# Attention, experts and a gated MLP on one core: the gate h*sigmoid(h) as one ScalarE function

## The edit

ScalarE evaluates the function `Silu` on the tile in place and signals the store. The sigmoid buffers, their semaphores and the multiplications on GpSimd and VectorE are gone; the function evaluated ahead of the stage on a single element per partition is `Silu` too. GpSimd keeps its other work (`scale` and `lo_w`) in the same order. The removed declarations of buffers and semaphores are left out below.

```diff
-            def sig_23(m, i):
+            def silu_23(m, i):
 
                 act.wait_ge(c23_done, m + 1)
-                if past(m, 1):
-                    act.wait_ge(g23_done, m)
-                act.activation(sg23, h23[i % 2], ACT.Sigmoid).then_inc(sig23_done, 1)
-
-            def sig_01(m, i):
+                act.activation(h23[i % 2], h23[i % 2], ACT.Silu).then_inc(g23_done, 1)
+
+            def silu_01(m, i):
 
                 act.wait_ge(c01_done, m + 1)
-                if past(m, 1):
-                    act.wait_ge(g01_done, m)
-                act.activation(sg01, h01[i % 2], ACT.Sigmoid).then_inc(sig01_done, 1)
+                act.activation(h01[i % 2], h01[i % 2], ACT.Silu).then_inc(g01_done, 1)
...
-            act.activation(act_warm, act_warm, ACT.Sigmoid)
+            act.activation(act_warm, act_warm, ACT.Silu)
...
-            def gate_23(m, i):
-
-                dve.wait_ge(sig23_done, m + 1)
-                dve.tensor_tensor(h23[i % 2], h23[i % 2], sg23, ALU.mult).then_inc(g23_done, 1)
...
-                    if past(m, 1) and not past(g, 1):
-                        gate_23(m - 1, (i - 1) % NPR)
...
-            def gate_01(m):
-
-                pool.wait_ge(sig01_done, m + 1)
-                h = h01[m % 2]
-                pool.tensor_tensor(h, h, sg01, ALU.mult).then_inc(g01_done, 1)
-
-            def gate_23(m):
-
-                pool.wait_ge(sig23_done, m + 1)
-                h = h23[m % 2]
-                pool.tensor_tensor(h, h, sg23, ALU.mult).then_inc(g23_done, 1)
...
-            for m in range(7, NPR * (NGRP - 1)):
-                if m % NPR in (1, 5) and 2 * (m // NPR) + 3 + m % NPR // 4 < 2 * NGRP:
-                    for j in range(2):
-                        scale(2 * (m // NPR) + 3 + m % NPR // 4, j)
-                gate_23(m)
-                gate_01(m)
-            for m in range(NPR * (NGRP - 1), NPR * NGRP):
-                gate_23(m)
-                gate_01(m)
+            for u in range(5, 2 * NGRP):
+                for j in range(2):
+                    scale(u, j)
```

More of the change, by code:

```diff
@@ L223, in attention_moe_mlp @@
         cb = y.put("cb", [P, 4, HW], F32)
-        sg01, sg23 = y.put("sg01", [P, 2 * HW], F32), y.put("sg23", [P, 2 * HW], F32)
         o = Shelf(nc, base, 16 * WLEN, SLOT * NPR)
@@ L327, in attention_moe_mlp @@
         first_kept, u_step, c23_done, c01_done = sem("first_kept"), sem("u_step"), sem("c23_done"), sem("c01_done")
-        sig01_done, sig23_done, g01_done, g23_done = (
-            sem("sig01_done"), sem("sig23_done"), sem("g01_done"), sem("g23_done"))
+        g01_done, g23_done = sem("g01_done"), sem("g23_done")
         g01_out = [sem(f"g01_out{n}") for n in range(2)]
@@ L1364, in group @@
                         keep_p1(m)
-                        sig_23(m - 1, (i - 1) % NPR)
+                        silu_23(m - 1, (i - 1) % NPR)
                     else:
                         if past(m, 1):
-                            sig_23(m - 1, (i - 1) % NPR)
+                            silu_23(m - 1, (i - 1) % NPR)
                         keep_p1(m)
                     if past(m, 1):
-                        sig_01(m - 1, (i - 1) % NPR)
+                        silu_01(m - 1, (i - 1) % NPR)
                     if not past(g, 1) and i == 1:
@@ L1430, in _ @@
             hi_w(1, 6)
-            sig_23(m_last, NPR - 1)
+            silu_23(m_last, NPR - 1)
             hi_w(1, 7)
-            sig_01(m_last, NPR - 1)
+            silu_01(m_last, NPR - 1)
             hi_g_plain(1, 0)
@@ L2260, in _ @@
             scale(3, 0)
-            gate_01(0)
             lo_w(0, 6)
-            gate_01(1)
             scale(3, 1)
-            gate_01(2)
             lo_w(0, 7)
-            for m in range(3, 7):
-                if m == 6:
-                    for j in range(2):
-                        scale(4, j)
-                gate_01(m)
-            lo_w(1, 0)
-            for m in range(7, NPR * (NGRP - 1)):
-                if m % NPR in (1, 5) and 2 * (m // NPR) + 3 + m % NPR // 4 < 2 * NGRP:
-                    for j in range(2):
-                        scale(2 * (m // NPR) + 3 + m % NPR // 4, j)
-                gate_23(m)
-                gate_01(m)
-            for m in range(NPR * (NGRP - 1), NPR * NGRP):
-                gate_23(m)
-                gate_01(m)
+            for j in range(2):
+                scale(4, j)
+            lo_w(1, 0)
+            for u in range(5, 2 * NGRP):
+                for j in range(2):
+                    scale(u, j)
             pool.wait_ge(tok_done, 1)
```

## The program it belongs to

```python
# attention: 8 batches, 8 heads, 576 tokens, 32 packed queries, head size 64
p_packed = sm_attn(p, k, v)
x = sm_attn(q, p_packed, p_packed)            # -> 4608 tokens x 512
# experts: each token goes to one of 8 (512 -> 1024 -> 512, relu)
for e in range(8):
    mask = expert_idx == e
    out[mask] = gate_w[mask, None] * (np.maximum(x[mask] @ w1[e], 0) @ w2[e])
# gated MLP: w_in 512 x 2048, w_out 2048 x 512
h = x @ w_in
g = h * (1.0 / (1.0 + np.exp(-h)))
return g @ w_out
```

## Where the time went without the edit

| what | before |
|---|---|
| median time of 3 runs (lowest to highest) | 1422.21 us (1419.89 to 1422.25) |
| the profiled execution: time; span | 1420.47 us; 1418.7 us |
| mean granted TensorE clock | 0.993 |
| TensorE busy (weight loads) | 1379.6 us, 97% (1244.4 us, 88%) |
| VectorE, ScalarE, GpSimd busy | 976.5, 460.7, 662.3 us (69%, 32%, 47%) |

### One profiled run, no edit

How to read it: one execution, slowest core, us unless ns; L and a number is a source line. 1 busy time by engine, 2 the same in 40 slices (tenths; PEclk the granted TensorE clock), 3 DMA queues, 4 the chain that set the end, 5 groups by cost and what they waited for, 6 DMA issues and landing times. The chain is left out here.

```text
span 1418.7 us, 27706 instructions
## 1 busy us (share of the span) xinstructions
PE 1379.6 (97%) x9507; PEld 1244.4 (88%) x9508; DVE 976.5 (69%) x1410; ACT 460.7 (32%) x681; POOL 662.3 (47%) x519
## 2 busy tenths in 40 slices
PE   8999999999999999999999999999989999999996
PEld 4676788778888888887999999999989999999996
DVE  4888665545555555576987777777897777777773
ACT  3887400330001120113433333434452333333331
POOL 1466707797702871508676767776521101110111
PEclk9999999999999999999999999999999999999998
DMA  9994764986623762545554555454763333433330
GB/s 350 365 354 151 258 166 110 251 263 167 211 70 104 215 214 69 136 91 177 154 141 115 139 134 133 114 138 120 260 219 131 131 127 130 140 126 129 122 119 30
DMA packets 296475, 233.22 MB, mean 164 GB/s; under 512 B 173656, under 2 KB 256984, under 8 KB 288864
## 3 DMA queue, kind: packets, MB, share of 16 engines
q1 hardware_dynamic: 261424, 154.88, 37.8%
q10 hardware_dynamic: 26736, 58.65, 12.5%
q0 software_dynamic: 8256, 18.96, 3.6%
HBM read 145.01 MB, written 87.42 MB: 164 GB/s over the span
## 5 line engine op out<-in xcount | busy, mean ns | idle before, releaser
L862 PE MATMUL ps<-wf,xf 128*128 128x256 f32 x3024 | 366.0, 284 | 4.2 <-DVE xf L1941 4.1
L862 PEld LDWEIGHTS ps<-wf,xf 128*128 128x128 f32 x3024 | 365.5, 193 | 4.6 <-ACT cb L1398 4.2
L862 PE MATMUL ps<-xf,wf 128*128 128x256 f32 x2646 | 319.4, 283 | 0.1
L862 PEld LDWEIGHTS ps<-xf,wf 128*128 128x128 f32 x2646 | 318.3, 192 | 0.4 <-ACT cb L1343 0.3
L862 PE MATMUL ps<-weights,xT 128*128 (+1 forms) x1008 | 241.8, 394 | 4.8 <-POOL weights L2083 2.5
L862 PE MATMUL ps<-weights,hT 128*128 (+1 forms) x1032 | 241.5, 390 | 2.7 <-DVE hT L1822 1.5
L862 PEld LDWEIGHTS ps<-weights,hT 128*128 128x128 f32 x1032 | 193.5, 188 | 43.6 <-issue 3.5
L862 PEld LDWEIGHTS ps<-weights,xT 128*128 128x128 f32 x1008 | 185.8, 188 | 44.2 <-issue 7.4
L2249 POOL DMA_INDIRECT out<-o_sb,tok_u x36 | 39.4, 1095 | 316.8 <-DVE o_sb L1991 266.5
L2083 POOL TENSOR_TENSOR weights<-stage,weights 128x1024 fp32r<-128x1024 f32 x56 | 132.5, 2398 | 110.5 <-ACT weights L1231 110.5
L1231 ACT CAST weights<-stage 128x1024 fp32r<-128x1024 f32 x56 | 58.0, 1052 | 370.5 <-PE ps L862 191.4
(11 more groups left out here) (233 smaller groups left out, 1716.9 us busy)
## 6 DMA issues: line engine op xcount, KB each, us to landing
g_rows<-h SPq DMA_DIRECT2D x144, 256.0 KB, 2.6
raw<-g_rows SPq DMA_DIRECT2D x36, 1024.0 KB, 4.9
stage<-w ACTq DMA_DIRECT2D x53, 512.0 KB, 4.3
w_forms<-fm ACTq DMA_DIRECT2D x16, 896.0 KB, 5.0
y_rows<-y_sb SPq DMA_DIRECT2D x43, 256.0 KB, 3.5
x_in<-x_rows SPq DMA_DIRECT2D x164, 64.0 KB
wf_f<-w_forms SPq DMA_DIRECT2D x11, 896.0 KB, 5.9
q_sb<-qT SPq DMA_DIRECT2D x8, 1152.0 KB, 10.0
```

The lines of the kernel that those rows point to most:

```text
L862: mm = pe.matmul(o, left(a_), right(b_), start=first and n == 0, stop=last and n == 2)
```

## Expected

TensorE was taken to set the pace, with gain only at the hand-over to the output product: 2.5 us of chain plus 2.5 us of clock, 5.0 us, would give 1417.2; predicted a little above, 1417.8 us, range 1414.5 to 1421.8.

## Timing with the edit

The edit saved 0.51% of the run time.

The changed kernel takes 1414.89 us (median of 8 runs, 1411.41 to 1416.81), the kernel before 1421.99 us in the same comparison. The ratio is 0.9949, 95% interval 0.9934 to 0.9965: about 7 us less. The profiled executions took 1413.06 and 1420.47 us; their spans, 1411.2 and 1418.7 us, are 7.5 us apart.

The account below looks back on a forecast made before the run.

Parts of the forecast that it names:

- the bulk of the gates: While the hidden layer is gated, TensorE is busy all the time, so taking multiplications off GpSimd gains nothing there.
- the new function costs what the sigmoid did: On ScalarE, the new function was expected to last about as long as the sigmoid.
- The feared exchange of tables: Two ScalarE table exchanges inside the hand-over chain, each at most 3.12 us, ending near 1426 us; chance of slower 0.07.
- The chain's three terms: At the hand-over to the output product, three links involving GpSimd shorten by 2.5 us together, out of 4.05 us TensorE idleness.
- The 1.1 us: Last weight subtraction before the output product, 3.12 us beside the last gate, expected about 2.0 alone: 1.1 us less.
- the 0.6: The sum that opens the hand-over chain takes 1.23 us against 0.60 for the next: 0.6 us less.
- The 0.8 us: VectorE's 0.80 us wait for the last weight's cast goes, as gated tiles are ready about 2 us sooner for SyncE.
- The half clock: After the hand-over pause TensorE's clock is 0.50 from 1059 to 1065 us; a shorter pause avoiding it saves 2.5 us.
- the forecast 1.5 us: TensorE idleness expected to remain at the hand-over to the output product, some 1.5 us of the 4.05.

## Review

### Why the prediction was right, and where it was short

**The outcome.** The forecast was 1417.8 us with a range of 1414.5 to 1421.8, and faster by over 0.2% as the likeliest; 1414.89 us was measured, at the low edge of the range, 0.5% faster. The direction and the place were right. The gain was forecast at about 4.4 us and is about 7; the range held by 0.4 us, which is in part luck, since a term of 2.6 us was left out of the sum.

**The main cause.** The gain is GpSimd's multiplications no longer slowing VectorE in the last of nine groups. VectorE works there without a gap, but for 0.6 us behind two casts, from 1006 us until TensorE takes up the second block of the output product, and that chain went from 53.00 to 48.40 us. TensorE's pause at its end went from 4.05 to 0.20 us. With multiplications of two scratch tiles put back in that group, which nothing waited for, it was 53.50 us long and the kernel took 1419.8 us (ratio to the kernel before 0.9997). With the stores of that group held back by fills with zeros instead, it was 49.91 us long, and the 1.51 us more stood beside two waits of VectorE, 0.73 and 0.87 us, that the kernel before does not have. Why the two engines' operations grow longer side by side no run shows; the traces show which did: a VectorE sum of two parts of `raw`, 0.69 us in the changed kernel, took 1.78 beside a multiplication, and a multiplication of 1.30 us took 3.07 beside a weight subtraction. Beside GpSimd's fills with zeros, which read nothing, a subtraction took 2.03 us, where it takes 2.02 with GpSimd idle. A sum that reads PSUM (`h<-ps,cb`) took 0.69 us at 1036.36 us beside the multiplication of 1036.34 to 1037.64 us, and the 72 of its line took 691 to 694 ns in the whole kernel before. In one pair the engine that began first lost nothing: the subtraction of 1028.82 us kept its 2.02 us, and the multiplication of 1029.98 us took 2.02 in place of 1.30.

**That the bulk of the gates buys nothing** was right. Between 850 and 900 us TensorE runs 419 matmuls with and without them. With the old gates in the last group alone, and the new function for the other eight, the kernel took 1419.47 us, ratio 0.9994.

**That the new function costs what the sigmoid did** was right: 633 ns against 632. The feared exchange of tables between it and the casts did not come. Each of the two traces has five instructions `ACT_TABLE_LOAD` on ScalarE, of 1.28 us each (the forecast took an exchange at up to 3.12). The last of them starts at 650.81 us before and at 651.00 us after, ahead of the first gated tile (677 us), and none follows. A weight cast of the last group takes 1688 ns in the changed kernel and 1687 before, and casts follow the function without idle time (at 1005.97 us behind a function of 0.62 us that starts at 1005.45).

**The chain's three terms, 1.1 + 0.8 + 0.6 = 2.5 us,** were too small, and this is the step that failed. The 1.1 us were to come from the last weight subtraction, the 0.6 from the sums that open the hand-over, and both held: the three last subtractions became 1.62 us shorter (1.1 of it in the last, 0.5 in the first), the sums 0.53. The 0.8 us, read as a wait for the last weight's cast, was none. VectorE's second of these subtractions lasted from 1047.36 to 1049.37 us; the chain view drops one instruction's tail there and writes "issue". The cast had ended at 1048.44. VectorE and ScalarE of the kernel before:

```profile
1047.36 2.01 DVE L1910 TENSOR_TENSOR wf<-wf_f,wf 128x1792 fp32r<-128x1792 f32 x1
```

```profile
1046.74 1.70 ACT L1309 CAST wf<-wf_f 128x1792 fp32r<-128x1792 f32 x1 [2.55 <-DMA wf_f<-w_forms]
```

SyncE did issue that load earlier (1034.11 in place of 1038.29 us), and the cast began at 1042.31 in place of 1046.74, but VectorE was not yet there to need it.

What was missing is what VectorE brought along from earlier in the group. The forecast took up the chain where the chain view does, near 1036 us. But the first sums of the group, 30 us earlier, took 4.05 us in place of 2.53, and the first two weight subtractions 4.98 in place of 3.87. These 2.6 us were still there at the hand-over. In the changed kernel with 2.78 us of other work laid on VectorE at 1008 us, TensorE resumed 2.60 us later, counted from the start of the chain. So TensorE's pause shrank to 0.20 us and not to 1.5.

**The half clock** was right in kind and size for the execution that was read. TensorE paused for 4.05 us and then ran at a granted clock of 0.50 until about 1065 us; after a pause of 0.20 us it stayed at 1.00, and the last 2856 matmuls took 2.49 us less, where 2.5 was forecast. That a shorter pause leaves the clock alone was the forecast's assumption, made from this one fall. The runs bear it out in part: after pauses of 1.71 and 2.26 us in two of them, both above the forecast 1.5 us, the clock stayed at 1.00, and it fell after 4.04 and 3.16 us, but not after 3.52. The runs give no length of the pause at which the clock falls. How often executions of the kernel before pay this isn't settled. Averaged over executions, the mean granted clock is 0.9941 for the kernel before (28 executions) and 0.9954 for the changed kernel (8, at another time); by my estimate 0.0013 of 1415 us, about 1.8 us of the gain, if other stretches have no part in it.

### What to carry to other kernels

Look for the stretch in which an engine that is 69% busy on average has next to no idle time (0.6 of 53.00 us here), and follow it back to its last real wait. What was laid on VectorE early in that stretch arrived at its end: 2.60 of 2.78 us, 45 us later. Work on GpSimd that nothing waits for wasn't free there: 16 multiplications of two scratch tiles made the chain 5.10 us longer than in the changed kernel, while beside fills with zeros VectorE's operations kept their length (3.95 and 2.03 us). The gates of the 128 tiles ahead of it cost nothing that showed. Where the chain view says "issue" between two operations of one engine, check in the order of time whether the engine was idle.

### What was not expected of the hardware

The clock after a pause. TensorE's granted clock fell to 0.50 after a pause of 4.04 us in one run (0.50 from 1060 to 1062 us) and 3.16 us in another, stayed at 1.00 after 1.71 and 2.26 us (at 1.00 to 1068 us in both), and also stayed at 1.00 after 3.52 us. In the last of these TensorE had paused for 0.28 and 0.26 us shortly before; but it had for 0.17 us ahead of the 4.04, and the clock fell. Busy time by stretch after the pauses of 3.16 and 3.52 us:

```profile
1059.00:1062.00 3.00, 3.00 (x16) 3.00 (x16) 2.66 (x4) 1.91 (x1) 0.00 (x0) 0.50 0.01 3
```

```profile
1062.00:1065.00 3.00, 3.00 (x27) 3.00 (x27) 2.69 (x3) 1.91 (x1) 0.00 (x0) 1.00 0.00 0
```

The stretch after the fall cost 2.5 us in the kernel before (345.44 against 342.95 us for the last 2856 matmuls), 2.50 with the multiplications of one scratch tile, 1.5 with the old gates in the last group (344.44), and nothing with those of two tiles. So the length of the pause alone doesn't decide, and why the 3.52 us passed without a fall stays open. One profiled execution need not stand for the median either. In the run with multiplications of one tile the profiled execution, with the fall, was the slowest of seven at 1418.47 us, and their median is 1416.87.

A multiplication on GpSimd whose two inputs are the same 128 x 512 tile took 1.04 us, one of two different tiles 1.30 us; the longer one slowed VectorE's chain by 5.10 us, the shorter by 2.96.
